# Gathers between weight conversions, and a wait per weight matrix, in a fused attention and two-network kernel

## The chip, the cores and the metric

The kernel runs on one core of one Trainium2 chip. The metric is the device time of one execution in microseconds (us). The kernel before was timed in three runs: 1204.02, 1205.57 and 1207.98 us; their median is 1205.57 us.

## What is computed

Three stages follow each other. Windowed attention over 4 batches, 8 heads and 576 positions gives a matrix x of 2304 rows and 512 columns. A mixture of 8 experts sends each row to its two best experts, and a second, gated network follows. Cut to what matters:

```python
def _moe_ref(x, w_gate, w_noise, noise, w1, w2):        # w1: [8, 512, 1024], w2: [8, 1024, 512]
    noisy_logits = x @ w_gate + np.log1p(np.exp(x @ w_noise)) * noise
    top2 = np.argpartition(-noisy_logits, 2, axis=1)[:, :2]
    ...                                                 # top2_w: softmax over the two
    for e in range(E):
        for k in range(2):
            mask = top2[:, k] == e
            h = np.maximum(x[mask] @ w1[e], 0.0)
            out[mask] += top2_w[mask, k, None] * (h @ w2[e])

def _moe2_ref(x, w_gate, w_val, w_out):
    g = x @ w_gate
    silu = g * (1.0 / (1.0 + np.exp(-g)))
    return silu * (x @ w_val) @ w_out

def reference(**kwargs):
    attn_out = _attn_ref(q, k, v)
    x = attn_out.transpose(0, 2, 1, 3).reshape(B * S, H * D)
    return _moe2_ref(_moe_ref(x, ...), ...)
```

## The kernel before

Each engine has an instruction stream of its own, written out by hand, and the streams meet at semaphores (`wait_ge`, `then_inc`). What an engine does is done in the order in which its stream has it.

**Rows and tiles.** Attention leaves x in HBM (`xrows`). The routing on DVE, with a few matmuls, gives each pair of a row and an expert a place in a list sorted by expert, in which every expert starts at a multiple of 128. The list has room for MT = 43 tiles of 128 rows. The table `tile_need` holds for each tile its expert's number plus one, `tile_slot` the parity of the expert's number, `done_need` for each expert how many tiles are through when it is done, plus one.

**The gathers.** GpSimd fetches the rows of a tile from `xrows` by an indirect DMA (L1053) into one of GB = 4 buffers; SP writes the buffer to `xsort` in HBM (L391), in the order of the tiles; ACT fetches tile t + 2 from there in step t (L903). A gather of tile t first waits until the write of tile t - 4 has landed (`xs_out`). All 43 gathers stand one behind another in GpSimd's stream.

**The weights.** An expert's two matrices are 8192 floats per partition (`EW`), in 8 chunks of CH = 1024: the first four are w1, the last four w2. Of each chunk GpSimd makes a rounded half (L1007) and the rest (L1009), which counts `w_lo` up by one, and then issues the load of the chunk after the next (L1002). The multiplications take three products of the two halves (`split3`, L483 to L485). There are two slots for converted experts. Experts 0 and 1 are converted while attention runs. For expert e from 2 on, `slot_free(e)` (L1057) waits until all tiles of expert e - 2 have left layer 2 (`m_y`), and its conversion follows. In the kernel before, expert 2's stands behind the 43 gathers. Experts 2 to 5 are in a loop of two turns with two experts each, 6 and 7 outside it. Behind the experts GpSimd converts the second network's weights and gathers its rows.

**The tile loop on PE.** `expert_step(t)` (L538) does layer 1 of tile t, then layer 2 of tile t - 1 in two halves, with the transposes of h and of the next x between and behind them. `layer1` reads `tile_need` and `tile_slot` from SBUF into registers of the sequencer (L507, L508) and waits until `w_lo` says that all 8 chunks of the tile's expert are converted (L509). `layer2` has no wait for weights. ACT and DVE make the operands' rounded halves and rests.

Of the kernel before, what the change touches and what calls it, by code (L numbers as in the profile page):

```python
# [23 lines left out]
I32 = mybir.dt.int32  # L24
ALU = mybir.AluOpType
ACT = mybir.ActivationFunctionType
AX = mybir.AxisListType
P = 128
# [13 lines left out]
D = HEADS * HEAD  # L42
E = 8
F = 1024
# [3 lines left out]
MT = (2 * N + E * (P - 1)) // P  # L48
ROW = 16 + D + 16
EW = (D * F + F * D) // P  # L50
CH = 1024
# [5 lines left out]
ROOM = 4096  # L57
GB = 4
CENTER = N // 2


C_ABOVE, C_ONE = 0, P
# [17 lines left out]
def build(nc, qt, kt, vt, cb, cm, cf, cr, ch, wgn, noise, wexp, wffn, out, xrows, xsort, ysort):  # L80
    ctx = ExitStack()
    with ctx:
        def sb(name, shape, dt=F32):
            return ctx.enter_context(nc.sbuf_tensor(name, shape, dt))
# [22 lines left out]

        ohs = sb("ohs", [P, 2, E, TT], BF16)
        tile_need = sb("tile_need", [1, MT], I32)
        tile_slot = sb("tile_slot", [1, MT], I32)  # L110
        done_need = sb("done_need", [1, E + 1], I32)
        tsum = sb("tsum", [1, MT])
# [143 lines left out]
        w_lo = sem("w_lo")  # L256
# [150 lines left out]
        def _(pe):  # L407
# [96 lines left out]
                mm.then_inc(m_xturned, 1)  # L504

            def layer1(t, first=False):
                need = pe.value_load(tile_need[0:1, bass.ds(t, 1)], min_val=1, max_val=E)  # L507
                slot = pe.value_load(tile_slot[0:1, bass.ds(t, 1)], min_val=0, max_val=1)  # L508
                pe.wait_ge(w_lo, (EW // CH) * need)  # L509
                pe.wait_ge(m_xlo, t + 1)  # L510
                for j in range(2):
                    if not first:
                        pe.wait_ge(m_relu, 2 * t - 1 + j)
                    for c in range(DC):
                        a = slot * (2 * EW) + (ROOM + c * F + j * 512)
                        mm = split3(ps_h[j][:], xT, c, wslice(a), wslice(a + EW), c == 0, c == DC - 1)
                    mm.then_inc(m_h, 1)

            def layer2(t, half, slot, first=False):
                if half == 0 and not first:  # L520
                    pe.wait_ge(m_ycopied, t)
                pe.wait_ge(m_hlo, 2 * t + half + 1)
                for c in range(4 * half, 4 * half + 4):
                    a = slot * (2 * EW) + (ROOM + D * F // P + c * D)
                    mm = split3(ps_y[:], hT, c, wslice(a), wslice(a + EW), c == 0, c == HC - 1)
                if half:
                    mm.then_inc(m_y, 1)
# [35 lines left out]
            before = E * (EW // CH)  # L563
# [69 lines left out]
        def _(dve):  # L633
# [43 lines left out]
            def link(ins):  # L677

                done[0] += 1
                ins.then_inc(rchain, 1)  # L680
                dve.wait_ge(rchain, done[0])
# [74 lines left out]
                                         cfs[0:1, K_IOTA:K_IOTA + MT].unsqueeze(2).to_broadcast(sh), ALU.is_le))  # L756
            link(nc.vector.tensor_reduce(tsum[:], tcmp, AX.X, ALU.add))
            link(nc.vector.tensor_scalar(tile_need[:], tsum[:], 1.0, None, ALU.add))
            link(nc.vector.tensor_copy(tile_slot[:], tsum[:]))
            link(nc.vector.tensor_scalar(tile_slot[:], tile_slot[:], 1, None, ALU.bitwise_and))  # L760
            link(nc.vector.tensor_scalar(done_need[:, 0:E], cum[0:1, 1, 1:E + 1], 1.0, None, ALU.add))

            nc.vector.tensor_scalar(done_need[:, E:E + 1], cum[0:1, 1, E:E + 1], 16.0, None, ALU.mult).then_inc(r_tables, 1)
# [231 lines left out]
        @block.gpsimd  # L995
        def _(pool):

            def load(n, m, u, src):

                if not (isinstance(n, int) and n < 2):  # L1000
                    pool.wait_ge(w_lo, n - 1)
                pool.dma_start(stage[u][:], src).then_inc(w_in[u], 16)  # L1002

            def convert(n, m, u, hi, lo):
                pool.wait_ge(w_in[u], 16 * (m + 1))

                nc.gpsimd.tensor_tensor(hi, stage[u][:], cvec(K_ONE, 1).to_broadcast([P, CH]), ALU.mult).then_inc(w_hi, 1)  # L1007
                pool.wait_ge(w_hi, n + 1)
                nc.gpsimd.tensor_tensor(lo, stage[u][:], hi.bitcast(F32), ALU.subtract).then_inc(w_lo, 1)  # L1009

            PER = EW // CH

            def raw(e, c):
                return wexp[bass.ds(e, 1), :, c * CH:(c + 1) * CH].rearrange("o p c -> (o p) c")

            def expert_weights(e, slot, last=False):

                for c in range(PER):
                    n, m = e * PER + c, e * (PER // 2) + c // 2
                    a = ROOM + slot * 2 * EW + c * CH  # L1020
                    convert(n, m, c % 2, wts[:, a:a + CH], wts[:, a + EW:a + EW + CH])
                    if c + 2 < PER:
                        load(n + 2, m + 1, c % 2, raw(e, c + 2))
                    elif not last:
                        load(n + 2, m + 1, c % 2, raw(e + 1, c + 2 - PER))
                    else:
                        load(n + 2, m + 1, c % 2, wffn[:, (c + 2 - PER) * CH:(c + 3 - PER) * CH])

            pool.wait_ge(qk_in[0], 48)
            for c in range(2):  # L1030
                pool.dma_start(stage[c][:], raw(0, c)).then_inc(w_in[c], 16)
            pool.wait_ge(const_in, 32)
            expert_weights(0, 0)
            expert_weights(1, 1)


            pool.wait_ge(r_const, 64)
            pool.wait_ge(r_tile_onehot, 1)

            for c in range(4):  # L1040
                part = slice(9 * c, 9 * c + 9)
                S = [P, 9, MT]
                nc.gpsimd.tensor_tensor(aval[:, part, :], aval[:, part, :],
                                        rvec(R_TOK, 2 * TT)[:, part].unsqueeze(2).to_broadcast(S),
                                        ALU.mult).then_inc(r_tile_token, 1)
            pool.wait_ge(r_index, 1)
            for t in range(MT):
                u = t % GB
                if t >= GB:
                    pool.wait_ge(xs_out[u], 16 * (t // GB))  # L1050
                if t == GB:
                    pool.wait_ge(m_xturned, 1)
                nc.gpsimd.indirect_dma_start(out=gath[u], out_offset=None, in_=xrows,  # L1053
                                             in_offset=bass.IndirectOffsetOnAxis(ap=ids[:, t:t + 1], axis=0)).then_inc(g_in[u], 16)


            def slot_free(e):  # L1057
                tiles = pool.value_load(done_need[0:1, bass.ds(e - 2, 1)], min_val=1, max_val=MT + 1)
                pool.wait_ge(m_y, tiles)

            with pool.Fori(1, E // 2 - 1) as m:
                for s in range(2):
                    slot_free(2 * m + s)
                    expert_weights(2 * m + s, s)
            slot_free(E - 2)
            expert_weights(E - 2, 0)
            slot_free(E - 1)
            expert_weights(E - 1, 1, last=True)


            def chunk_pair(p, last=False):
                for u in range(2):
                    k = 2 * p + u
                    n, m = k + E * PER, p + E * (PER // 2)
                    a = k * (2 * CH)
                    convert(n, m, u, wts[:, a:a + CH], wts[:, a + CH:a + 2 * CH])
                    if not last:
                        load(n + 2, m + 1, u, wffn[:, (k + 2) * CH:(k + 3) * CH])

            def gather_pair(i):  # L1080
                if i >= GT:
                    pool.wait_ge(f_xturned, i - GT + 1)
                for k, dst in enumerate((ya, yb)):
                    nc.gpsimd.indirect_dma_start(out=dst[i % GT], out_offset=None, in_=ysort,  # L1084
                                                 in_offset=bass.IndirectOffsetOnAxis(ap=posi[:, k, i:i + 1], axis=0)).then_inc(ab_in[i % GT], 16)

            chunk_pair(0)
            slot_free(E)
            for p in range(1, 5):
                chunk_pair(p)  # L1090
            for u in range(GB):
                pool.wait_ge(xs_out[u], 16 * ((MT - 1 - u) // GB + 1))
            stored = pool.value_load(done_need[0:1, E:E + 1], min_val=16, max_val=16 * MT)
            pool.wait_ge(y_out, stored)
            nc.gpsimd.tensor_tensor(all_stored[:], cvec(K_ONE, 1), cvec(K_ONE, 1), ALU.mult).then_inc(y_stored, 1)
            pool.wait_ge(y_stored, 1)
            for i in range(GT):
                gather_pair(i)
            pool.wait_ge(m_y, MT + 1)
            for p in range(5, 8):  # L1100
                chunk_pair(p)
            for i in range(GT, 2 * GT):
                gather_pair(i)
            chunk_pair(FCH // 2 - 1, last=True)
            for i in range(2 * GT, TT):
                gather_pair(i)
# [85 lines left out]
```

## Time and profile before

| | |
|---|---|
| median of three runs | 1205.57 us (1204.02 to 1207.98) |
| profiled execution, span | 1202.9 us; the page gives no time of its own beside it |
| PE busy | 1139.0 us, 95% |
| GpSimd (POOL) busy | 483.7 us, 40% |
| DVE, ACT busy | 412.6 us, 293.3 us |
| granted clock of PE, mean | 0.974 |
| DMA | 129.26 MB |

The span goes from the first to the last instruction of one profiled execution. In the profile PE is the matmul engine, PEld its weight loads, PEldq the rows of its sequencer (register loads, waits), POOL is GpSimd. The granted clock is the share of 2.4 GHz that the matmul engine was given, so 0.50 is 1.2 GHz. The attention stage ends at about 130 us, the routing at about 165, the expert tiles run from 171 to 729 us and the second network to the end.

### The profile page before, as it was taken

The page shows a single profiled execution, that of the slowest core. Times are in us where ns is not written, and L with a number is a line of the kernel's source. Part 1 is how long each engine was busy: PE and PEld are TensorE (multiplying, and loading weights), DVE is VectorE, ACT ScalarE, POOL GpSimd, SP SyncE. Part 2 cuts the span into 40 slices and gives each one's busy share as a digit, 9 for nine tenths or more (in the row PEclk, how much of TensorE's full clock was granted, in tenths as well). Part 3 has the DMA queues.
Part 4 walks back from the last instruction along what each step waited for, and adds up shares of the span by engine and source line. Part 5 has one row for each costly group of instructions (what it writes and reads, how often), then busy time and mean ns, then how long its engine had stood idle before and what let it go on. Part 6 is the DMA issues. An engine that isn't in the chain of part 4 may idle for free.

```text
span 1202.9 us, 19407 instructions
## 1 busy us (share of the span) xinstructions
PE 1139.0 (95%) x6316; PEld 1002.6 (83%) x6317; DVE 412.6 (34%) x703; ACT 293.3 (24%) x675; POOL 483.7 (40%) x335
## 2 busy tenths in 40 slices
PE   7999439997899999999999998999999999999998
PEld 7999437886688888888888887999999999999997
DVE  6677452222122222222222224342232333323322
ACT  5777401121111111111112112221121121211211
POOL 5883054458483838392967517710010010100000
PEclk9999669999899999999999999999999999999999
DMA  8998338884242424332333322301020020200000
GB/s 251 285 314 274 64 111 280 271 261 131 70 142 81 135 79 126 100 124 94 131 122 121 106 79 77 98 27 53 1 79 0 0 78 0 78 0 0 27 1 27
DMA packets 62637, 129.26 MB, mean 107 GB/s; under 512 B 12784, under 2 KB 20976, under 8 KB 62608
## 3 DMA queue, kind: packets, MB, share of 16 engines
q0 software_dynamic: 18128, 64.42, 18.2%
q1 hardware_dynamic: 32240, 42.17, 10.8%
q10 hardware_dynamic: 12240, 22.29, 5.4%
q8 instruction: 18, 0.29, 0.1%
q14 instruction: 11, 0.09, 0.0%
HBM read 94.21 MB, written 34.64 MB: 107 GB/s over the span
## 4 chain that ended last, share of the span: by engine, by line
PE 80%; DMA 8%; POOL 4%; issue 3%; SPq 2%; DVE 2%; ACT 1%; POOLq 0%; ACTq 0%; DVEq 0%
PE bank L483 11%; PE bank L485 11%; PE bank L484 10%; PE bank L587 4%; PE bank L589 4%; PE bank L588 4%; PE wide L587 4%; PE wide L589 4%; PE wide L588 4%; PE bank L419 3%; PE wide L605 3%; DMA rest<-xrows,ids 3%; PE wide L606 3%; PE wide L607 3%; DMA xsort<-rest 3%
## 5 line engine op out<-in xcount | busy, mean ns | idle before, releaser
L1007 POOL TENSOR_TENSOR wts<-stage,cfs 128x1024 fp32r<-128x1024 f32 x82 | 156.1, 1904 | 129.7 <-PE bank L485 119.6
L1009 POOL TENSOR_TENSOR wts<-stage,wts 128x1024 fp32r<-128x1024 f32 x82 | 196.6, 2398 | 6.4
L483 PE MATMUL bank<-wts,xin 128*128 x344 | 141.7, 412 | 13.7 <-POOL wts L1009 10.5
L779 DVE TENSOR_TENSOR hid<-wide,hid 128x512 fp32r<-128x512 f32 x86 | 59.5, 691 | 266.9 <-ACT hid L911 254.1
L483 PE MATMUL bank<-wts,hid 128*128 x344 | 140.3, 408 | 0.3 <-ACT rest L920 0.3
L911 ACT CAST hid<-wide 128x512 fp32r<-128x512 f32 x86 | 50.5, 587 | 363.7 <-PE wide L534 323.0
L485 PE MATMUL bank<-wts,xin 128*128 x344 | 137.8, 401 | 0.0
L484 PE MATMUL bank<-wts,xin 128*128 x344 | 137.8, 401 | 0.0
L485 PE MATMUL bank<-wts,hid 128*128 x344 | 136.6, 397 | 0.0
L484 PE MATMUL bank<-wts,hid 128*128 x344 | 135.8, 395 | 0.0
L1084 POOL DMA_INDIRECT rest<-ysort,posi x36 | 34.4, 955 | 249.8 <-PE bank L570 240.1
L787 DVE TENSOR_SCALAR rest<-bank 128x512 f32<-128x512 f32 x86 | 59.5, 692 | 140.8 <-PE bank L485 137.0
L587 PE MATMUL bank<-xin,wts 128*128 128x384 f32 x288 | 97.7, 339 | 2.4 <-DVE xin L812 2.4
L587 PE MATMUL wide<-xin,wts 128*128 128x384 f32 x288 | 97.6, 339 | 0.0
L589 PE MATMUL bank<-xin,wts 128*128 128x384 f32 x288 | 97.5, 338 | 0.0
L589 PE MATMUL wide<-xin,wts 128*128 128x384 f32 x288 | 97.5, 338 | 0.0
L588 PE MATMUL wide<-xin,wts 128*128 128x384 f32 x288 | 97.4, 338 | 0.0
L588 PE MATMUL bank<-xin,wts 128*128 128x384 f32 x288 | 97.4, 338 | 0.0
L483 PEld LDWEIGHTS bank<-wts,xin 128*128 128x128 f32 x344 | 65.9, 192 | 28.9 <-issue 14.8
L485 PEld LDWEIGHTS bank<-wts,xin 128*128 128x128 f32 x344 | 65.6, 191 | 16.1
L485 PEld LDWEIGHTS bank<-wts,hid 128*128 128x128 f32 x344 | 64.9, 189 | 15.9
L484 PEld LDWEIGHTS bank<-wts,xin 128*128 128x128 f32 x344 | 66.0, 192 | 14.1
(126 smaller groups left out, 1935.9 us busy)
## 6 DMA issues: line engine op xcount, KB each, us to landing
stage<-wexp POOLq DMA_DIRECT2D x64, 512.0 KB, 4.0
xsort<-rest SPq DMA_DIRECT2D x43, 256.0 KB
ysort<-rest ACTq DMA_DIRECT2D x43, 256.0 KB
rest<-xsort ACTq DMA_DIRECT2D x42, 256.0 KB
stage<-wffn POOLq DMA_DIRECT2D x18, 512.0 KB, 3.8
arena<-vt SPq DMA_DIRECT2D x24, 260.0 KB, 4.1
arena<-kt SPq DMA_DIRECT2D x24, 256.0 KB, 3.8
arena<-qt SPq DMA_DIRECT2D x48, 96.0 KB, 4.3
```

What stands on the lines that cost most here:

```text
L419: mm = pe.matmul(ps_s[s][0:QT, a * P:(a + 1) * P], q_sb[u][:, s, a, :], k_sb[u][:, a, :], start=True, stop=True)
L483: pe.matmul(dst, lhs[:, 0, c, :], w_hi_at, start=first, stop=False)
L484: pe.matmul(dst, lhs[:, 0, c, :], w_lo_at, start=False, stop=False)
L485: return pe.matmul(dst, lhs[:, 1, c, :], w_hi_at, start=False, stop=last)
L587: pe.matmul(dst[:, 0:GN], hi, xin[:, 0, c, :], start=(c == 0), stop=False)
L588: pe.matmul(dst[:, 0:GN], hi, xin[:, 1, c, :], start=False, stop=False)
L589: mm = pe.matmul(dst[:, 0:GN], lo, xin[:, 0, c, :], start=False, stop=(c == DC - 1))
L779: nc.vector.tensor_tensor(hT[:, 1, cs, :], wide[0][:, half, :].rearrange("p (c i) -> p c i", c=4), hT[:, 0, cs, :].bitcast(F32), ALU.subtr ...
L787: nc.vector.tensor_scalar(h_sb[:, 512 * j:512 * (j + 1)], bank[j][:], 0.0, None, ALU.max).then_inc(m_relu, 1)
L911: nc.scalar.copy(hT[:, 0, 4 * half:4 * half + 4, :], wide[0][:, half, :].rearrange("p (c i) -> p c i", c=4)).then_inc(m_hhi, 1)
L1007: nc.gpsimd.tensor_tensor(hi, stage[u][:], cvec(K_ONE, 1).to_broadcast([P, CH]), ALU.mult).then_inc(w_hi, 1)
L1009: nc.gpsimd.tensor_tensor(lo, stage[u][:], hi.bitcast(F32), ALU.subtract).then_inc(w_lo, 1)
```

## The change

GpSimd issues AHEAD = 43 - 2 x 8 = 27 gathers, waits for the free slot, and converts expert 2 with two more gathers behind each of the eight chunks, behind the chunk's load. Expert 3 follows outside the loop, which now has one turn, for experts 4 and 5. On PE `layer1` waits for the tile's expert less its last four chunks, through a new table `tile_before` that holds the expert's number, and `layer2` reads `tile_need` and waits for all eight. Nothing else differs.

```diff
+AHEAD = MT - 2 * (EW // CH)
...
+        tile_before = sb("tile_before", [1, MT], I32)
...
             def layer1(t, first=False):
-                need = pe.value_load(tile_need[0:1, bass.ds(t, 1)], min_val=1, max_val=E)
+                before = pe.value_load(tile_before[0:1, bass.ds(t, 1)], min_val=0, max_val=E - 1)
                 slot = pe.value_load(tile_slot[0:1, bass.ds(t, 1)], min_val=0, max_val=1)
-                pe.wait_ge(w_lo, (EW // CH) * need)
+                pe.wait_ge(w_lo, (EW // CH) * before + F * D // (P * CH))
                 pe.wait_ge(m_xlo, t + 1)
...
             def layer2(t, half, slot, first=False):
+                if half == 0:
+                    need = pe.value_load(tile_need[0:1, bass.ds(t, 1)], min_val=1, max_val=E)
+                    pe.wait_ge(w_lo, (EW // CH) * need)
                 if half == 0 and not first:
                     pe.wait_ge(m_ycopied, t)
...
-            link(nc.vector.tensor_copy(tile_slot[:], tsum[:]))
-            link(nc.vector.tensor_scalar(tile_slot[:], tile_slot[:], 1, None, ALU.bitwise_and))
+            link(nc.vector.tensor_copy(tile_before[:], tsum[:]))
+            link(nc.vector.tensor_scalar(tile_slot[:], tile_before[:], 1, None, ALU.bitwise_and))
...
-            def expert_weights(e, slot, last=False):
+            def expert_weights(e, slot, last=False, between=lambda c: None):
...
                         load(n + 2, m + 1, c % 2, wffn[:, (c + 2 - PER) * CH:(c + 3 - PER) * CH])
+                    between(c)
...
-            for t in range(MT):
+            def gather(t):
                 u = t % GB
                 if t >= GB:
                     pool.wait_ge(xs_out[u], 16 * (t // GB))
...
+            def gather_some(c):
+                for t in range(AHEAD + 2 * c, min(AHEAD + 2 * c + 2, MT)):
+                    gather(t)
+
+            for t in range(AHEAD):
+                gather(t)
+            slot_free(2)
+            expert_weights(2, 0, between=gather_some)
+            slot_free(3)
+            expert_weights(3, 1)
+            with pool.Fori(2, E // 2 - 1) as m:
-            with pool.Fori(1, E // 2 - 1) as m:
                 for s in range(2):
                     slot_free(2 * m + s)
                     expert_weights(2 * m + s, s)
```

## Rows read from the trace of the kernel before

**Rows 1.** The page: busy time, PE's slices, and one of the costliest groups.

```profile
PE 1139.0 (95%) x6316; PEld 1002.6 (83%) x6317; DVE 412.6 (34%) x703; ACT 293.3 (24%) x675; POOL 483.7 (40%) x335
...
PE   7999439997899999999999998999999999999998
...
L787 DVE TENSOR_SCALAR rest<-bank 128x512 f32<-128x512 f32 x86 | 59.5, 692 | 140.8 <-PE bank L485 137.0
```

**Rows 2.** Waits: engine and line, for whom, total us, times, longest.

```profile
POOL wts L1007 <- PE bank L485: 119.6, 7, 21.5
...
POOL all_stored L1095 <- DMA ysort<-rest: 21.7, 1, 21.7
...
PE bank L483 <- POOL wts L1009: 10.5, 1, 10.5
```

**Rows 3.** PE in order of time: start, us, engine, line, what, idle before.

```profile
294.05 0.60 PE L534 MATMUL wide<-cfs,rest 128*128 128x128 f32 x4
305.18 0.79 PE L483 MATMUL bank<-wts,xin 128*128 x1 [10.54 <-POOL wts L1009]
...
319.72 0.39 PE L485 MATMUL bank<-wts,hid 128*128 x1
...
320.31 0.48 PE L483 MATMUL bank<-wts,xin 128*128 x1
```

**Rows 4.** Window: stretch, length, busy us by engine, granted clock, DMA share, GB/s.

```profile
305.00:308.00 3.00, 2.82 (x7) 2.24 (x8) 0.00 (x0) 0.00 (x0) 0.58 (x1) 0.50 0.38 89
```

**Rows 5.** Window of one undisturbed step.

```profile
320.31:332.87 12.56, 12.56 (x63) 10.25 (x62) 3.36 (x5) 2.25 (x5) 11.06 (x7) 1.00 0.30 88
```

**Rows 6.** GpSimd in order of time: gathers, third expert's first and last chunk.

```profile
215.19 0.94 POOL L1053 DMA_INDIRECT rest<-xrows,ids  x1 [3.30 <-DMA xsort<-rest]
...
225.25 0.95 POOL L1053 DMA_INDIRECT rest<-xrows,ids  x1 [5.26 <-DMA xsort<-rest]
226.50 0.95 POOL L1053 DMA_INDIRECT rest<-xrows,ids  x1 [0.30 <-issue]
...
260.99 1.90 POOL L1007 TENSOR_TENSOR wts<-stage,cfs 128x1024 fp32r<-128x1024 f32 x1 [0.33 <-issue]
...
302.48 2.34 POOL L1009 TENSOR_TENSOR wts<-stage,wts 128x1024 fp32r<-128x1024 f32 x1
```

**Rows 7.** Line L1053, the gathers: ns min/median/max, first and last start.

```profile
L1053 POOL DMA_INDIRECT rest<-xrows,ids x43: 942/947/1017, 165.2 to 259.7; - x43
```

**Rows 8.** GpSimd in order of time: first conversions of the next two experts.

```profile
320.32 1.89 POOL L1007 TENSOR_TENSOR wts<-stage,cfs 128x1024 fp32r<-128x1024 f32 x1 [14.27 <-PE bank L485]
...
383.12 1.89 POOL L1007 TENSOR_TENSOR wts<-stage,cfs 128x1024 fp32r<-128x1024 f32 x1 [17.79 <-PE bank L485]
```

**Rows 9.** GpSimd: two loads, six chunks apart, of an expert outside the loop.

```profile
518.55 0.58 POOL L1002 DMA_DIRECT2D stage<-wexp  x1 [0.30 <-POOL wts L1009]
...
550.27 0.58 POOL L1002 DMA_DIRECT2D stage<-wexp  x1 [0.30 <-POOL wts L1009]
```

**Rows 10.** Windows of the gathers and of the conversion behind them.

```profile
226.00:244.00 18.00, 18.00 (x90) 14.73 (x89) 4.65 (x7) 3.33 (x6) 7.77 (x9) 1.00 0.84 256
...
261.00:306.00 45.00, 34.46 (x165) 28.04 (x164) 9.40 (x14) 6.75 (x12) 38.96 (x24) 0.90 0.49 153
```

**Rows 11.** PE's sequencer (PEldq) and weight loads within one step: ns, first start.

```profile
L522 PEldq FUSED_REGOPS  x1: 42/42/42, 448.4 to 448.4; - x1
...
L483 PEld LDWEIGHTS bank<-wts,hid x1: 188/188/188, 451.4 to 451.4; 128*128 128x128 f32 x1
...
L507 PEldq TENSOR_LOAD <-tile_need x1: 299/299/299, 455.6 to 455.6; - x1
...
L508 PEldq TENSOR_LOAD <-tile_slot x1: 300/300/300, 456.3 to 456.3; - x1
...
L513 PEldq FUSED_REGOPS  x1: 47/47/47, 457.2 to 457.2; - x1
...
L483 PEld LDWEIGHTS bank<-wts,xin x1: 190/190/190, 458.4 to 458.4; 128*128 128x128 f32 x1
```

## The prediction

> **What bounds the kernel now.** I read the busy table and the slices first [rows 1]: PE is busy 1139.0 of 1202.9 us, and in the slices it falls off in two places only, the start up to some 180 us and the tenth slice (271 to 301 us), whose digit is 7. The list of waits then gives the tenth slice a name [rows 2]: a matmul of an expert (L483) waited once, 10.5 us, for a GpSimd conversion (L1009). No other wait of an expert matmul on GpSimd stands there. In the order of time on PE [rows 3] this is the tile loop's step 10: the four transposes that end step 9 start at 294.05, and the first matmul of step 10 starts at 305.18. It also starts slowly: that matmul takes 0.79 us, one at the end of the step 0.39, and after the idle stretch the granted clock is 0.50 (the 1.2 GHz level) from 305 to 308 us [rows 4]; by the next step it is 1.00 (2.4 GHz) again [rows 5]. An undisturbed step of two layers takes 12.56 us with PE busy for all of it [rows 5].
>
> Why GpSimd is late is in its own order of time [rows 6, 7]. Gathers stand in its queue ahead of the third expert's conversion. The last of 43 starts at 259.7, the first conversion at 260.99, and eight chunks, 5.65 us from one to the next ((302.48 + 2.34 - 260.99 - 4.3) / 7, 4.3 being the two operations of one chunk), end with the eighth's low half at 302.48 + 2.34 = 304.82. PE's step 10 opens with the first tile of the third expert and waits for all eight.
>
> **The change, part by part.**
>
> *27 gathers, then the third expert.* Gather 26 (the 27th) starts at 225.25 in the trace of before, and what precedes it on GpSimd, SP and the DMA queues is not changed. So GpSimd is at the wait for a free slot by 226.5 instead of 259.7. That wait is now the one that decides: slot 0 is free when the last tile of expert 0 has left layer 2. The reference's own inputs, sent through its gate, give 617, 585, 566, 548, 542, 560, 611 and 579 rows, thus five tiles for each expert and 40 in all. The trace agrees where it can show it: the conversions of the two experts behind start at 320.32 and 383.12, 62.8 us or five steps apart [rows 8], the first of these at the end of step 10, when ten tiles are through. Tile 4 leaves layer 2 in step 5. Step 10 would open at 294.4 (a step's transposes start 0.24 us behind its last matmul and the next step 0.59 us behind it, as from 319.72 to 320.31, so 294.05 - 0.24 + 0.59), step 5 ended four steps before, at 294.4 - 4 x 12.56 = 244.2, and a conversion released by such an end starts together with the next step's first matmul (320.32 and 320.31) [rows 3, 8]. So the third expert's conversion starts at 244.2 instead of 261.0, and GpSimd idles 18 us before it.
>
> *Two gathers between chunks.* A chunk of an expert that isn't in the loop takes 5.29 us ((550.27 - 518.55) / 6) [rows 9]; the third expert's now is such code. A gather takes 0.95 us and the next follows after 0.30 [rows 6, 7], two are 2.5 us, so a chunk takes 7.8 us. The fourth chunk is ready at 244.2 + 3 x 7.8 + 4.4 = 272.0, the eighth at 244.2 + 7 x 7.8 + 4.4 = 303.2. GpSimd comes to the fourth expert at 306.6, and its slot is free at the end of step 10 in either case. The other side of the bound: if gathers come at the pace that they had when each waited for a buffer, 94.5 us from the first to the 43rd or 2.25 us each [rows 7], a chunk takes 5.65 + 4.5 = 10.15 us and the eighth is ready at 319.6. I take 1.25, since the waits of before came from a chain (gather, then SP's write to xsort, then the gather four later) that took 10.1 us in a full DMA system where GpSimd waited longest for it (215.19 to 225.25), while the interleaved order gives it two chunks, 15.6 us. The DMA engines were 0.84 busy while the gathers ran one upon another, and 0.49 in the 45 us after them [rows 10]; even if all of that work (34.5 x 0.84 + 45 x 0.49 = 51 us) fell into the 62 us of the new order, they would be 0.82 busy. A stage load had one chunk's time, 5.7 us, and no conversion waited for it; now it has two gathers more. SP and ACT keep their order; the gathered tile 27 is fetched in step 25, some 180 us later.
>
> *PE waits per matrix.* Layer 1 of tile 10 now needs four chunks, at 272.0, with 22 us to spare before 294.4. Layer 2 of tile 10 comes in step 11, 5.5 us behind its start: 294.4 + 12.56 + 5.5 = 312.5 on the array. PE's sequencer meets that wait about 3 us earlier, at 309.5, and the eighth chunk is there at 303.2, 6 us before. So the stall goes and the clock has no reason to fall.
>
> *One more register load per tile.* Layer 2 reads tile_need and waits once more, 43 times. The neighbours: from the start of L507's load to that of L508's is 0.7 us, and L508's load with the product and two waits behind it takes 0.9 (456.3 to 457.2) [rows 11]; I count 0.9 us of sequencer time. The sequencer passes layer 2's wait at 448.4 while the array loads the weights of that matmul at 451.4; these 3 us cover it. In layer 1, where two such loads stand together already, the lead is 1.2 us (457.2 to 458.4) and the step still has no gap [rows 5, 11]. I take zero; without the cover it would be 43 x 0.9 = 39 us. Behind the waiting instruction stand layer 2's matmuls and the transposes of h, for which ACT and DVE would wait.
>
> The Trainium skill, "DMA: Bandwidth & Descriptors", section "Latency and other measured facts", puts the floor of such a register load at about 600 ns. The rows show 299 and 300 ns for two of them [rows 11]. By the page's figure the added load would cost an estimated 1.2 us of sequencer time (0.3 us more than 0.9), which is still inside the lead, and the sum stays.
>
> *Tables.* DVE writes tile_before where it copied into tile_slot; the number of operations in that chain is the same. Zero.
>
> **The sum.** Without the stall step 11 starts at 294.4 + 12.56 = 307.0; in the trace it starts at 320.31 [rows 3]. That is 13.3 us: 10.5 of wait, 2.8 of slow matmuls and restart. What is late next? From step 11 to the end of the experts PE's slices are full [rows 1], and all seven slot waits of GpSimd (119.6 us together) end by PE, the longest 21.5 us, as does by a store of PE's result the 21.7 us wait at L1095 [rows 2]. All of this is timed from PE and moves forward with it; there is no absolute time that could catch PE further on. So the span goes from 1202.9 to 1189.6 us. The page gives no time of the profiled execution beside its span; the median of the runs, 1205.57, lies 2.7 us above it, and with the same around the new span the forecast is 1192.2 us (-1.1%).
>
> **Rivals.**
> A. *Slower: the added load is exposed.* If the sequencer's lead isn't there where layer 2 begins (each tile pays the load), it costs up to 39 us, and 1205.6 - 13.3 + 39 = 1231 us. It decides against the change from 13.3 / 43 = 0.31 us a tile. For it: the lead at layer 1 is only 1.2 us, and the sequencer has two loads there each step. Against: 3 us of lead at the place itself [rows 11]. 4%.
> B. *A wait in layer 2 takes the place of that in layer 1.* From a chunk time of about 8.7 us on, the eighth chunk comes after 309.5. At the bound of 10.15 us it comes at 319.6: PE stands 319.6 - 312.5 = 7.1 us, and the clock and restart cost 2.8 again, 9.9 together. The gain is 3.4 us, 1202 us. For it: all gathers and loads go through one queue. Against: the 15.6 us above. 6%.
> C. *Gathers held up by DVE.* If each of the 14 gathers ahead of the eighth chunk stood behind one DVE operation, 0.69 us (L787 in [rows 1]), that would be 9.7 us: ready at 312.9, so a wait of 3.4 us at the sequencer and 0.4 us on the array, 3.2 us if the clock falls for it: 1193 to 1196 us. Against: DVE worked 4.65 of 18 us beside the gathers of before, and 43 gathers took 942 to 1017 ns, median 947 [rows 7, 10]. 3%.
> The Trainium skill, "SBUF — State Buffer", section "SBUF: two separate sides", says that DVE in some modes locks GpSimd out of the ports through which it writes a gather's descriptors, which would act as case C; the even gather times show no such lockout.
> D. *No change.* The 13.3 us are handed back further on (at the switch to the second network, where the wait for stored rows ends on a DMA), or PE's stall has another cause than the rows name: 1205.6 us. Against: [rows 2] name one releaser, and its end at 304.82 precedes the restart by 0.36 us. 4%.
>
> **Chances and range.** Forecast 83%, A 4%, B 6%, C 3%, D 4%. A measurement of this kernel tells 0.3%, 3.6 us, from no change. B at its bound (1202) lies on that border, I count it half to each side. Faster 0.83 + 0.03 + 0.03 = 0.89, within 0.3% 0.04 + 0.03 = 0.07, slower 0.04. The runs of before spread by 4 us, so the forecast's own range is 1189 to 1195; towards case B I let it reach 1199.
>
> **What would show it.** Right: no wait of L483 on L1009; granted clock 1.00 from 182 to 700 us; the third expert's first conversion at 244.2, two gathers behind each of its chunks 7.8 us apart, the eighth low half done near 303; steps of 12.56 us; the last expert matmul 13.3 us earlier. Wrong: steps of over 12.6 us throughout (A), a PE gap near 312 us in step 11 (B), steps earlier by 13 us but the second network starting no earlier (D).

## The result

| | before | after |
|---|---|---|
| median | 1205.42 us (1204.02 to 1207.98, 4 runs) | 1185.3 us (1183.17 to 1187.14, 4 runs) |
| profiled execution, span | 1202.9 us | 1182.0 us (1183.78 us with what lies around it) |
| ratio | | 0.984, interval 0.981 to 0.986 |

The changed kernel is 20 us faster. The forecast was 1192.2 us, the range 1189 to 1199, so the time lies below the range: the sum promised 13.3 us, and 20 came. One execution of all those in this document, of the kernel with only the gathers moved, fell into a slower state, with 1468.72 us at a mean granted clock of 0.72, and is left out of its median below.

The page of the changed kernel (span; busy times; slices of PE and of its granted clock):

```profile
span 1182.0 us, 19543 instructions
...
PE 1127.5 (95%) x6316; PEld 994.6 (84%) x6317; DVE 412.2 (35%) x703; ACT 293.3 (25%) x675; POOL 484.0 (41%) x334
...
PE   7999439999999999999999999999999999999998
...
PEclk9999759999999999999999999999999999999999
```

The digit 7 in the tenth slice is gone [rows 1]. PE is busy 11.5 us less than before, although its work is the same: a part of that is the slow matmuls behind the stall, the rest is not explained by it. The lines of the changed kernel are numbered higher: the three products of a multiplication are L485 to L487 (before L483 to L485), the transposes of h L539 (L534), the two operations of a conversion L1012 and L1014 (L1007 and L1009), the gather L1059 (L1053), and L1111 was L1095. Its list of waits:

```profile
POOL wts L1012 <- PE bank L487: 132.1, 7, 20.8
...
POOL all_stored L1111 <- DMA ysort<-rest: 21.3, 1, 21.3
```

The matmul of an expert that waited for GpSimd [rows 2] does not stand in the list any more. The slot waits are seven again, since the third expert's is now one that takes time and the one before the fourth expert takes none. PE in order of time, the first matmul of step 6, then step 10, and in step 11 the first matmul of layer 2:

```profile
242.75 0.48 PE L485 MATMUL bank<-wts,xin 128*128 x1
...
292.35 0.60 PE L539 MATMUL wide<-cfs,rest 128*128 128x128 f32 x4
292.71 0.48 PE L485 MATMUL bank<-wts,xin 128*128 x1
...
304.84 0.60 PE L539 MATMUL wide<-cfs,rest 128*128 128x128 f32 x4
305.20 0.48 PE L485 MATMUL bank<-wts,xin 128*128 x1
...
310.87 0.40 PE L485 MATMUL bank<-wts,hid 128*128 x1
```

The transposes that end step 9, step 10's first matmul 0.36 us behind them, and step 11 at 305.20, where [rows 3] had 10.5 us of idle time. One step is 305.20 - 292.71 = 12.49 us, not 12.56. The whole stretch of the experts in one window (columns as in [rows 4]):

```profile
182.00:700.00 518.00, 518.00 (x2487) 424.47 (x2486) 139.31 (x207) 92.31 (x164) 321.55 (x215) 1.00 0.44 140
```

PE is busy for all of 518 us at a granted clock of 1.00. GpSimd in order of time, from the 27th gather on:

```profile
220.96 0.94 POOL L1059 DMA_INDIRECT rest<-xrows,ids  x1 [2.20 <-DMA xsort<-rest]
242.64 1.89 POOL L1012 TENSOR_TENSOR wts<-stage,cfs 128x1024 fp32r<-128x1024 f32 x1 [20.73 <-PE bank L487]
244.61 2.40 POOL L1014 TENSOR_TENSOR wts<-stage,wts 128x1024 fp32r<-128x1024 f32 x1
247.31 0.61 POOL L1007 DMA_DIRECT2D stage<-wexp  x1 [0.30 <-POOL wts L1014]
248.23 1.00 POOL L1059 DMA_INDIRECT rest<-xrows,ids  x1 [0.30 <-issue]
249.53 0.95 POOL L1059 DMA_INDIRECT rest<-xrows,ids  x1 [0.30 <-issue]
250.50 1.91 POOL L1012 TENSOR_TENSOR wts<-stage,cfs 128x1024 fp32r<-128x1024 f32 x1
...
299.58 2.38 POOL L1014 TENSOR_TENSOR wts<-stage,wts 128x1024 fp32r<-128x1024 f32 x1
...
305.43 1.90 POOL L1012 TENSOR_TENSOR wts<-stage,cfs 128x1024 fp32r<-128x1024 f32 x1
```

The 27th gather is followed by a wait of 20.7 us for the slot, then come the conversion, the load, two gathers 1.3 us apart, and the next chunk 7.86 us behind the first. The eighth low half ends at 299.58 + 2.38 = 301.96. PE began the experts 2.4 us earlier in this execution than in that of before; with these 2.4 us added it is 304.4, 1.2 us later than the forecast 303.2. The fourth expert follows at 305.43 without idle time.

**Where 20.9 us of span come from.** Three landmarks of the two traces, each the start of a matmul: the first expert matmul at 171.55 and 169.17, the last at 728.40 and 710.55, the last gate matmul of the second network at 1193.60 and 1172.69. So 2.4 us were gained in attention and routing, 15.5 in the experts and 3.1 behind them. The first is variation between executions: over six traces with this layout of memory, changed stall or not, the first expert matmul starts between 169.2 and 174.0. The other two hold 13.3 us of stall, and 43 x 0.07 = 3.0 and 3.1 us of something that also reaches the second network, whose code and order the change does not touch. The remaining 0.8 us went at the start of the experts, where step 0 was slow for longer: the granted clock of the first 12.49 us behind the first expert matmul was 0.77, and 0.89 before.

### The profile page after: what moved, and what is told of

Same layout as the page of the kernel before. It is cut to its first block, busy times and chain, and to the rows that moved or that the text cites. A ratio compares the mean times of both kernels' runs of the same rounds, so it can differ in the third digit from the quotient of the medians.

```text
span 1182.0 us, 19543 instructions
## 1 busy us (share of the span) xinstructions
PE 1127.5 (95%) x6316; PEld 994.6 (84%) x6317; DVE 412.2 (35%) x703; ACT 293.3 (25%) x675; POOL 484.0 (41%) x334
## 4 chain that ended last, share of the span: by engine, by line
PE 91%; DMA 3%; SPq 2%; DVE 2%; issue 1%; ACT 1%; POOL 1%; ACTq 0%; DVEq 0%; POOLq 0%
PE bank L485 14%; PE bank L487 14%; PE bank L486 14%; PE bank L592 4%; PE bank L594 4%; PE bank L593 4%; PE wide L592 4%; PE wide L594 4%; PE wide L593 4%; PE wide L539 3%; PE wide L610 3%; PE wide L612 3%; PE wide L611 3%; PE bank L421 2%; PE wide L447 2%; PE bank L502 2%
## 5 line engine op out<-in xcount | busy, mean ns | idle before, releaser
L1012 POOL TENSOR_TENSOR wts<-stage,cfs 128x1024 fp32r<-128x1024 f32 x82 | 156.0, 1902 | 141.5 <-PE bank L487 132.1
L1014 POOL TENSOR_TENSOR wts<-stage,wts 128x1024 fp32r<-128x1024 f32 x82 | 196.8, 2400 | 6.4
L485 PE MATMUL bank<-wts,xin 128*128 x344 | 140.8, 409 | 2.9 <-DVE xin L778 2.9
L485 PE MATMUL bank<-wts,hid 128*128 x344 | 139.5, 406 | 0.4 <-issue 0.4
L487 PE MATMUL bank<-wts,xin 128*128 x344 | 136.9, 398 | 0.0
L487 PE MATMUL bank<-wts,hid 128*128 x344 | 135.8, 395 | 0.0
L485 PEld LDWEIGHTS bank<-wts,xin 128*128 128x128 f32 x344 | 65.4, 190 | 17.2 <-issue 3.5
L487 PEld LDWEIGHTS bank<-wts,xin 128*128 128x128 f32 x344 | 65.2, 190 | 15.7
L487 PEld LDWEIGHTS bank<-wts,hid 128*128 128x128 f32 x344 | 64.6, 188 | 15.5
```

What stands on the lines that cost most here:

```text
L485: pe.matmul(dst, lhs[:, 0, c, :], w_hi_at, start=first, stop=False)
L487: return pe.matmul(dst, lhs[:, 1, c, :], w_hi_at, start=False, stop=last)
```

## The experiments

The address of an operand, below, is that in the compiled program, in bytes of a partition. The tensors lie one behind another in the order in which they are declared. `wts` holds the weights and starts at 18368. `xin` and `hid` hold the activations' halves, the matmuls' other operand; in the kernel before they start at 202528 and 214816. The change declares tile_before between them and `wts`; its 43 integers of 4 bytes take 192 bytes, since in the compiled program every tensor starts at a multiple of 32.

### The new table alone

```diff
         tile_need = sb("tile_need", [1, MT], I32)
+        sb("pad", [1, MT], I32)
```

> The kernel before with an unused table of 43 integers between tile_need and tile_slot, where the change puts tile_before; every tensor behind it, those of attention, xin and hid, moves up by 192 bytes per partition, and nothing else differs. The question is the 7 us beyond the forecast: steps of 12.49 us for 12.56, the second network 3.1 us shorter, attention and routing 2.4 us shorter. Address theory (the matmuls' operands lie at other addresses): about 7 us faster than before, 1198 to 1200 us, step 12.49 us. Theory of the execution (a whole run or a program is faster or slower for reasons outside the kernel's layout): 1205 us, step 12.56. Theory of the changed code (the streams of GpSimd or PE as changed make the rest faster): 1205 us, step 12.56.

Measured: 1198.84 us (9 runs; ratio to before 0.995, interval 0.992 to 0.997). The step is 12.49 us, the second network 458.2 us. An unused table makes the kernel 6 us faster; the address theory holds, and the two others, which expected 1205 us and 12.56 us, fall. One wait of PE in this kernel:

```profile
PE bank L484 <- POOL wts L1010: 12.6, 1, 12.6
```

It is 2.1 us longer than in [rows 2]: nine steps of 0.07 us are 0.6 of it, and the rest is that of the gathers, behind which the third expert's conversion started 91.1 us after the first expert matmul in this execution, and 89.4 before. A faster PE gives back a part of its gain at a wait whose end it doesn't set.

### The change without the shift

```diff
         tile_need = sb("tile_need", [1, MT], I32)
-        tile_before = sb("tile_before", [1, MT], I32)
...
         hid = sb("hid", [P, 2 * HC * P], F32R)
+        tile_before = sb("tile_before", [1, MT], I32)
```

> The changed kernel with tile_before declared behind all other tensors, so that these keep the addresses of the kernel before; nothing else differs. Address theory: the stall alone is gone, 1192 us, step 12.56 us, second network 461 us from its first gate matmul to its last. Theory of the changed code: as the changed kernel, 1185 us, step 12.49. Theory of the execution: anything from 1185 to 1192, not tied to the layout.

Measured: 1191.78 us (6 runs; ratio 0.989, interval 0.986 to 0.992). This is the change as it was forecast, and the forecast was 1192.2. No matmul of an expert waits for GpSimd here either. First in this kernel's trace come the transposes at the same place of steps 13 and 40, 27 steps apart (the window cuts the group of four to two), then the gate matmuls of the second network (ns min/median/max, first and last start):

```profile
341.68 0.38 PE L540 MATMUL wide<-cfs,rest 128*128 128x128 f32 x2
...
680.81 0.38 PE L540 MATMUL wide<-cfs,rest 128*128 128x128 f32 x2
...
L593 PE MATMUL bank<-xin,wts x288: 333/338/418, 719.8 to 1174.6; 128*128 128x384 f32 x144
...
L593 PE MATMUL wide<-xin,wts x288: 337/338/343, 724.1 to 1180.9; 128*128 128x384 f32 x144
```

(680.81 - 341.68) / 27 = 12.56 us a step, and the second network takes 1180.9 - 719.8 = 461.1 us. The same rows of the changed kernel:

```profile
338.65 0.38 PE L539 MATMUL wide<-cfs,rest 128*128 128x128 f32 x2
...
675.88 0.38 PE L539 MATMUL wide<-cfs,rest 128*128 128x128 f32 x2
...
L592 PE MATMUL bank<-xin,wts x288: 333/337/657, 714.6 to 1166.4; 128*128 128x384 f32 x144
...
L592 PE MATMUL wide<-xin,wts x288: 333/337/341, 720.3 to 1172.7; 128*128 128x384 f32 x144
```

(675.88 - 338.65) / 27 = 12.49 us, and 458.1 us. The two kernels differ in the place of one table. The gate matmul beside `wide` has a median of 337 ns where the unshifted has 338.

### Each half of the change alone

The wait per matrix, with all 43 gathers first:

```diff
-            for t in range(AHEAD):
-                gather(t)
-            slot_free(2)
-            expert_weights(2, 0, between=gather_some)
-            slot_free(3)
-            expert_weights(3, 1)
-            with pool.Fori(2, E // 2 - 1) as m:
+            for t in range(MT):
+                gather(t)
+            with pool.Fori(1, E // 2 - 1) as m:
```

> PE waits per matrix, and GpSimd issues all 43 gathers first as before (table where the change has it). By the sum on record the fourth chunk is ready at 282 us, before step 10 at 294, and the eighth at 305, before PE's sequencer meets layer 2's wait at 309.5: no stall, the whole gain without the gathers moved, 1185 us. Rival, the gathers matter: a stall of some us at step 10 or 11, 1190 us or more.

Measured: 1187.64 us (5 runs; ratio 0.985, interval 0.982 to 0.989), and no wait of an expert matmul for GpSimd. GpSimd in order of time, the eighth chunk's low half and the fourth expert's first conversion:

```profile
302.08 2.40 POOL L1014 TENSOR_TENSOR wts<-stage,wts 128x1024 fp32r<-128x1024 f32 x1
...
308.91 1.88 POOL L1012 TENSOR_TENSOR wts<-stage,cfs 128x1024 fp32r<-128x1024 f32 x1 [3.21 <-PE bank L487]
```

and PE of the same kernel in order of time:

```profile
296.06 0.60 PE L539 MATMUL wide<-cfs,rest 128*128 128x128 f32 x4
296.42 0.48 PE L485 MATMUL bank<-wts,xin 128*128 x1
...
308.91 0.48 PE L485 MATMUL bank<-wts,xin 128*128 x1
```

The eighth chunk is ready at 304.5, 8 us behind the start of step 10, where the kernel before would have stood; layer 2 of tile 10 comes at 308.9 + 5.5 = 314.4. From the first to the last expert matmul this kernel takes 541.1 us, the changed one 541.4. The medians are 1187.64 us and, in two sets of runs, 1185.3 and 1186.81, with intervals that overlap. So this half has the whole gain, as far as the runs can tell.

The gathers between the chunks, with PE's waits as before:

```diff
-                before = pe.value_load(tile_before[0:1, bass.ds(t, 1)], min_val=0, max_val=E - 1)
+                need = pe.value_load(tile_need[0:1, bass.ds(t, 1)], min_val=1, max_val=E)
...
-                pe.wait_ge(w_lo, (EW // CH) * before + F * D // (P * CH))
+                pe.wait_ge(w_lo, (EW // CH) * need)
...
-                if half == 0:
-                    need = pe.value_load(tile_need[0:1, bass.ds(t, 1)], min_val=1, max_val=E)
-                    pe.wait_ge(w_lo, (EW // CH) * need)
```

> Two gathers between the chunks of the third expert, while PE waits for all eight chunks in layer 1 as before (table where the change has it, unused by PE). The eighth chunk is done at 302.0 in the trace after, step 10 would open at 292.7: a stall of some 9.6 us and 2.6 us of slow clock, 12.2 us over the changed kernel, 1197.5 us. Rival, the start of the conversion 17 us earlier is what counts: as the changed kernel, 1185 us.

Measured: 1198.6 us (11 runs; ratio 0.994, interval 0.992 to 0.996). PE at the stall:

```profile
306.17 0.79 PE L485 MATMUL bank<-wts,xin 128*128 x1 [9.32 <-POOL wts L1011]
```

9.3 us of wait, and step 10 takes 24.46 us, 12.0 over an undisturbed one. Against the kernel with the unused table alone, 1198.84 us, this half brings nothing that the medians can tell, and between the two traces' first and last expert matmuls 1.9 us (555.1 to 553.2): the conversion starts 18 us earlier (73.3 us behind the first expert matmul for 91.1), but each of its chunks has two gathers behind it and 7.86 us in place of 5.65, which gives nearly all of it back.

### More register loads

```diff
                 if half == 0:
                     need = pe.value_load(tile_need[0:1, bass.ds(t, 1)], min_val=1, max_val=E)
+                    need = pe.value_load(tile_need[0:1, bass.ds(t, 1)], min_val=1, max_val=E)
...
                     pe.wait_ge(w_lo, (EW // CH) * need)
```

(four such lines added)

> The changed kernel with four more register loads of tile_need ahead of the wait in layer 2, five in all. At 0.74 us each they take 3.7 us of sequencer time (and the wait 0.1) in place of 0.8. The lead on record is 3 us: theory of cover, some 0.8 us a tile come to light, a step of about 13.3 us and 1185 + 43 x 0.8 = 1219 us, with a gap on PE in front of layer 2 alone. Rival, the array waits for each load: 43 x 4 x 0.74 = 127 us more. Other rival, the sequencer catches up within the step: 1185 us.

Measured, one run: 1219.48 us; the average step from 13 to 40 is 13.21 us, and the experts take 573.8 us in place of 541.1 (the changed kernel, run again beside it), 0.76 us more a tile. PE has a gap in front of the first matmul of layer 2, as in this step, and the waits of the weight loads have one line for it, 45 times:

```profile
456.67 0.49 PE L485 MATMUL bank<-wts,hid 128*128 x1 [0.46 <-issue]
...
PEld bank L485 <- issue: 44.2, 45, 2.1
```

Five loads are over the lead of 3 us by about as much as the sum says, and one load, as in the change, is under it. In the changed kernel the sequencer's rows within one step (ns, first and last start) are

```profile
L523 PEldq TENSOR_LOAD <-tile_need x1: 299/299/299, 445.2 to 445.2; - x1
...
L524 PEldq ALU_OP  x1: 36/36/36, 445.9 to 445.9; - x1
...
L527 PEldq FUSED_REGOPS  x1: 47/47/47, 446.1 to 446.1; - x1
...
L485 PEld LDWEIGHTS bank<-wts,hid x2: 187/188/188, 448.0 to 448.7; 128*128 128x128 f32 x2
```

so the added load starts at 445.2, its wait passes at 445.9 and m_hlo's behind it at 446.1; the array loads the weights of that matmul at 448.0. The lead shrank from 3.0 to 1.9 us and is still there, and the step is 12.49 us with the added load and, in the kernel with the unused table, without it.

### Other layouts

All of these are the changed kernel with tile_before declared last and an unused table of so many bytes behind tile_need, as here with 160:

```diff
         tile_need = sb("tile_need", [1, MT], I32)
+        sb("pad", [1, 40], I32)
```

> The changed kernel with tile_before behind all other tensors and an unused table of 32 bytes per partition where the change puts tile_before: attention's tensors, xin and hid lie 32 bytes above those of the kernel before, a multiple of 64 for the first time. If what counts is where an operand starts within 64 bytes, the layouts so far (both 32 past a multiple of 64) would be alike, and they are not; so if a smaller grain than 128 counts at all, this one differs from both: a step under 12.49 us. If only the place within 128 bytes counts, either 12.49 or 12.56 us.

> As before it, with 64 bytes. Theory of 128: xin starts 96 past a multiple of 128, as in the changed kernel, so 12.49 us a step and 458.1 us from the first to the last gate matmul of the second network. Theory of 256: xin starts 96 past a multiple of 256 where the changed kernel has 224 and the kernel before 32, so it can be either.

> As before it, with 128 bytes. Theory of 128: xin starts 32 past a multiple of 128, as in the kernel before, so 12.56 us a step and 461.1 us. Theory of 256: not those two together.

With the 192 bytes ahead of `xin` (`sb("pad", [1, 48], I32)`):

> As before it, with the 192 bytes between rest and xin, so that only xin and hid, the operands that matmuls take from the activations, move, and rest and attention's tensors stay. If it is xin and hid that count: 12.49 us a step and 458.1 us, all of the gain in the experts and in the second network. If it is rest (what ACT and DVE read and write, and the DMAs' buffers): 12.56 us and 461.1 us.

> As the kernel with 128 bytes, with 160: operands start at a multiple of 64 again, as with 32 bytes. If the place within 128 bytes sets the pace, 12.487 us a step and 459.4 us for the second network as there; if it doesn't, other values than those, and nothing simpler than the full address is left.

> As before it, with 96 bytes: xin and hid start at a multiple of 128. Steps so far by the shift: 0 bytes 12.56, 32 bytes 12.487, 64 bytes 12.51, 128 bytes 12.51, 160 bytes 12.29, 192 bytes in the changed kernel 12.49. If a start at a larger power of two is what is fast, this one is at or under 12.29; if not, 12.29 to 12.56 us like the others.

> As before it, with 224 bytes: xin and hid start at a multiple of 256. A start at a power of two as the cause: the fastest of all, under 12.29 us; otherwise some value between 12.29 and 12.56.

Two of them were run five times each, with the changed kernel once more beside the first:

> The layout of the one look with 128 bytes, timed. In its trace the experts took 541.3 us and the second network 455.3, against 541.4 and 458.1 of the changed kernel; the attention stage, whose time moves from run to run, was longer. Layout theory: about 2.8 us faster than the changed kernel, 1182 to 1183 us, and the same step and second network times as in that look (12.51, 455.3). If the pace of matmuls isn't tied to the layout but to the run, they change from that look to this.

> The changed kernel, unaltered, beside the others: 1185 us, step 12.49 us, second network 458.1 us again if the layout sets the pace.

> The layout of the one look with 160 bytes, timed: 1175.6 us there, with steps of 12.29 us and 456.0 us for the second network. Layout theory: 1175 to 1177 us again and the same two numbers. Theory of the run: back to about 1185 us and 12.49.

| shift of xin and hid | distance from wts to xin | step | second network | time |
|---|---|---|---|---|
| 0 (the change without the shift) | 184160 | 12.56 | 461.1 | 1191.8 (6 runs) |
| 32 | 184192 | 12.49 | 459.4 | 1186.0 (1) |
| 64 | 184224 | 12.51 | 458.2 | 1188.7 (1) |
| 96 | 184256 | 12.33 | 454.8 | 1180.7 (1) |
| 128 | 184288 | 12.51 | 455.3 and 454.9 | 1185.0 (5) |
| 160 | 184320 | 12.29 | 456.0 and 456.0 | 1176.7 (5) |
| 192 (changed kernel) | 184352 | 12.49 | 458.1 and 457.7 | 1186.8 (5), 1185.3 (4) |
| 192, xin and hid alone | 184352 | 12.51 | 457.3 | 1183.7 (1) |
| 224 | 184384 | 12.52 | 455.6 | 1182.7 (1) |

Steps and the second network repeat from trace to trace of one layout (12.56, 461.1 in two kernels; 12.49 in five traces with the shift of 192; 12.29 in two with 160), so they belong to the layout and not to the run. Single times carry the spread of attention on top, and so do medians of five: the layout with 128 bytes was expected at 1182 to 1183 us and has 1185.0, 1.8 us under the changed kernel beside it and not 2.8, although its step and second network came as expected. What was expected of the places within 128 or 256 bytes did not come. Shifts of 0 and 128 have the same place within 128 and differ (461.1 and 455.3 us), and so do 32 and 160 (12.49 and 12.29); in the fastest, xin starts at a multiple of neither 128 nor 256. xin and hid carry most of it: moved alone they give 12.51 for 12.56 us. Moving the tensors beside them, `rest` and attention's, gives the last 0.02, and these are in the matmuls of `wts` with xin and hid too, whose operands then lie at the same addresses in both kernels. So more counts than a matmul's own two operands. The layout with 160 bytes, timed, is 1176.65 us (ratio to before 0.976, interval 0.974 to 0.978). Its rows, as above:

```profile
337.08 0.38 PE L541 MATMUL wide<-cfs,rest 128*128 128x128 f32 x2
...
669.00 0.38 PE L541 MATMUL wide<-cfs,rest 128*128 128x128 f32 x2
...
L594 PE MATMUL bank<-xin,wts x288: 333/334/525, 707.3 to 1157.0; 128*128 128x384 f32 x144
...
L594 PE MATMUL wide<-xin,wts x288: 333/334/346, 713.1 to 1163.2; 128*128 128x384 f32 x144
```

(669.00 - 337.08) / 27 = 12.29 us.

### Weights moved as well

```diff
+        sb("pad", [1, 40], I32)
         wts = sb("wts", [P, ROOM + 2 * 2 * EW], F32R)
```

(and no table behind tile_need)

> The 160 bytes stand in front of wts in place of behind tile_need, so that the weights move up with xin and hid and their distance is that of the kernel before. If a matmul's pace is set by the distance between its two operands (they meet in one place of the memory): 12.56 us a step as in the kernel before. If the addresses of xin and hid alone set it: 12.29 us. Anything else: both the weights' own address and the others' count.

Measured, one run: 1192.15 us.

```profile
341.89 0.38 PE L541 MATMUL wide<-cfs,rest 128*128 128x128 f32 x2
...
680.65 0.38 PE L541 MATMUL wide<-cfs,rest 128*128 128x128 f32 x2
...
L594 PE MATMUL bank<-xin,wts x288: 333/338/658, 719.5 to 1174.7; 128*128 128x384 f32 x144
...
L594 PE MATMUL wide<-xin,wts x288: 337/338/342, 725.3 to 1181.1; 128*128 128x384 f32 x144
```

(680.65 - 341.89) / 27 = 12.55 us a step and 461.6 us: xin and hid are where they were in the fast layout, and the pace is that of the kernel before. The other way round, 160 bytes ahead of `wts` and 160 behind tile_need:

```diff
+        sb("pad0", [1, 40], I32)
         wts = sb("wts", [P, ROOM + 2 * 2 * EW], F32R)
...
         tile_need = sb("tile_need", [1, MT], I32)
+        sb("pad", [1, 40], I32)
```

> 160 unused bytes in front of wts and 160 behind tile_need: the weights and the tables lie 160 bytes above those of the kernel before, xin, hid and the rest 320, so that the distance between the two operands is that of the kernel with 160 bytes while every address differs from it. Theory of the distance: 12.29 us a step and 456 us for the second network. Theory of the activations' own address (64 above the layout with 256, which nothing so far has shown): anything between 12.29 and 12.56, without a reason to be 12.29.

Measured, one run: 1174.1 us.

```profile
338.36 0.38 PE L542 MATMUL wide<-cfs,rest 128*128 128x128 f32 x2
...
668.84 0.38 PE L542 MATMUL wide<-cfs,rest 128*128 128x128 f32 x2
...
L595 PE MATMUL bank<-xin,wts x288: 333/334/525, 707.0 to 1156.8; 128*128 128x384 f32 x144
...
L595 PE MATMUL wide<-xin,wts x288: 333/334/347, 712.8 to 1163.0; 128*128 128x384 f32 x144
```

(668.84 - 338.36) / 27 = 12.24 us and 456.0 us. The addresses of weights and activations differ from the fast layout's and the distance does not; the step is 0.05 us shorter still. So with the distance kept, the pace stays close, and with xin and hid kept and the distance changed, it goes: the distance sets most of it. What is left over, 0.01 us a step in the first of the two runs and 0.05 in the second, of 0.27 between slow and fast, is not of the distance. In the second run it lies in the first 12 matmuls behind the transposes, which take 2.83 us in layer 1 and 2.82 in layer 2's second half, for 2.85 and 2.85 in the fast layout; the later ones start 0.227 us apart in both (0.234 in the kernel before). Two limits remain: each of the two runs was made once, and `xin` and `hid` always moved together, as did `wts` and the staging buffers behind it.

### The fast layout without the change

```diff
         tile_need = sb("tile_need", [1, MT], I32)
+        sb("pad", [1, 40], I32)
```

(in the kernel before)

> The kernel before with an unused table of 160 bytes behind tile_need and nothing of the change. Layout theory: 43 steps 0.27 us shorter are 11.5 us and the second network 5.2 us, 16.7 us together, from which 2.4 us go back since PE comes to step 10 that much earlier and waits longer for the same conversion: 1190.6 us, more than the whole change brought by its stall alone. If the layout's gain needs the change: 1205 us.

Measured: 1190.74 us (4 runs; ratio 0.988, interval 0.985 to 0.990), with the stall at

```profile
PE bank L484 <- POOL wts L1010: 13.6, 1, 13.6
```

40 integers that nobody reads are worth 14.7 us (1205.46 to 1190.74; 12 to 18 by the interval), about as much as the stall that the change removes. The wait is 3.1 us longer than in [rows 2]; 2.4 of them were expected, since PE comes to it earlier.

## Why the prediction was wrong, point by point

**The step that failed is the one on the tables.** It says "the number of operations in that chain is the same. Zero." That is true of DVE's operations, and the new table itself was not costed: it moves every tensor declared behind it by 192 bytes, and with them the distance between the matmuls' operands. In its place the runs showed 0.07 us a step, 3.0 us over 43, and 3.1 us in the second network, 6.1 us where the sum has zero. In medians it is 6 us without the change (1204.91 to 1198.84 in one comparison), and 5.0 us (1191.78 to 1186.81) or 6.5 us (to 1185.3) with it.

**The sum of the rest held.** The stall and the clock behind it were put at 13.3 us; the kernel with the change and without the shift has 1191.78 us for a forecast of 1192.2, 13.1 us under the kernel before beside it. From the first to the last expert matmul it takes 543.9 us for 556.8, 12.9 us less. That the time agrees to 0.4 us is partly luck: the interval of this comparison goes from 9 to 17 us.

**GpSimd's times held.** The conversion starts 0.1 us before the first matmul of step 6 (242.64 and 242.75), where the forecast had them together. A chunk takes 7.86 us for 7.8, and the eighth is ready 8.9 us before the array begins layer 2 of tile 10 (301.96 and 310.87), where 9.3 were forecast (303.2 and 312.5). The two gathers behind a chunk never waited for a buffer, as argued from the round trip of 10 us, so rival B was not met. All 43 gathers took 942 to 1016 ns, also those beside the conversions, which leaves nothing of rival C.

**The register load was hidden**, by 1.9 us that are left of the 3 us; it and its wait took 1.1 us of the lead, where 0.9 were counted. With four more loads rival A appears, at the price per tile that the lead gives. By the Trainium skill ("DMA: Bandwidth & Descriptors", "Latency and other measured facts"), a register load has a floor of about 600 ns; the measured one at this place took 299 ns (median of its 43: 304), and the measurement decides.

**What was late next** was nothing, as said; the gain was not handed back, which was rival D.

**What the prediction did not see of its own parts.** It gave both halves as parts of one gain. By its own numbers the fourth chunk of the kernel before (261.0 + 3 x 5.65 + 4.4 = 282.4) was ready ahead of step 10 and the eighth (304.8) ahead of layer 2's wait at 309.5, so the wait per matrix alone would do; the run says the same.

**The range** was too narrow below for a reason that the profile of before can't show: a pace of matmuls that depends on where their operands lie.

## What to carry to other kernels

A wait for all of a thing, where the consumer first needs a part, is worth splitting before the producer is made faster: here that alone took the stall away, and starting the producer 18 us earlier alone brought under 2 us. Any edit that declares a tensor moves the ones behind it; compare kernels at the same addresses (declare the new one last) before a gain of half a per cent is put down to the edit. And a kernel bound by TensorE can still get faster by a few unused bytes between the weights and the activations, which have to be found by trying: a shift of 160 in place of 192 brings this one from 1186.8 to 1176.65 us.

## What the runs showed of the hardware

The pace of full-rate matmuls, at a granted clock of 1.00 and without idle time, depends on where their operands lie, and most of all on the distance between the addresses of the two in a partition. Over eight distances 32 bytes apart a step of 48 matmuls and 12 transposes took 12.29 to 12.56 us, 2.2% between the ends, and the second network 454.8 to 461.1 us. The best distance for the experts (184320 bytes from `wts` to `xin`; 12.29) is not the best for the second network (184256; 454.8). No rule for it was found. 184320 is 45 x 4096 and the only one of the eight that is a multiple of 256, but 184256, which is not, is almost as fast with 12.33, and 184288 between them has 12.51. Why a distance is fast stays open, as does the rest of 0.01 to 0.05 us a step that it doesn't account for.
